# Two heads per product: masked scores times v, and inverse times sum, in a fused recurrent-attention kernel

**Trace summary.** One profiled execution on the slowest core, in us unless ns is written; L12 is line 12 of the kernel. 1 busy time (PEld: TensorE's weight loads), 2 busy tenths in 40 slices (PEclk: granted clock), 3 DMA queues, 4 the chain that ended last, 5 costly groups with the idle time before them and its releaser, 6 DMA issues.

```text
span 854.3 us, 30420 instructions
## 1 busy us (share of the span) xinstructions
PE 778.7 (91%) x13477; PEld 721.5 (84%) x13477; DVE 509.4 (60%) x754; ACT 387.6 (45%) x521; POOL 363.5 (43%) x815
## 2 busy tenths in 40 slices
PE   4869888888999997788799999999999999999998
PEld 4767777777888886777688999999999999999998
DVE  5987567556657653323258469633796247853485
ACT  2223433433344434343356267721777118661285
POOL 5288888888888888885002100112002120030200
PEclk9899999999999997889999999999999999999999
DMA  8999789587596644643251010100101001110001
GB/s 112 154 140 145 113 115 132 107 115 121 107 122 111 134 96 94 169 74 68 72 166 34 1 38 19 47 1 1 38 19 47 1 1 38 30 36 1 1 0 47
DMA packets 255326, 61.23 MB, mean 72 GB/s; under 512 B 245568, under 2 KB 250588, under 8 KB 255196
## 3 DMA queue, kind: packets, MB, share of 16 engines
q1 hardware_dynamic: 183548, 46.83, 29.4%
q10 hardware_dynamic: 71648, 12.46, 10.4%
HBM read 45.10 MB, written 14.16 MB: 69 GB/s over the span
## 4 chain that ended last, share of the span: by engine, by line
PE 80%; issue 6%; SPq 4%; DVE 3%; ACT 3%; DMA 2%; ACTq 1%; DVEq 0%
PE p L1069 42%; PE p L710 15%; PE p L872 4%; PE p L809 4%; PE p L819 3%; PE p L1161 3%; PE p L838 2%; SPq L288 2%; PE p L732 2%; PE p L776 2%; PE p L857 2%; PE p L796 1%; DMA stage<-in_w_dram 1%; ACT s_sb L491 1%; SPq L265 1%
## 5 line engine op out<-in xcount | busy, mean ns | idle before, releaser
L458 POOL TENSOR_TENSOR t_half<-t_half,prod 128x30 f32<-128x30 f32 (+4 forms) x360 | 143.2, 398 | 28.2
L455 POOL TENSOR_TENSOR prod<-t_half,t_pair 128x30 f32<-128x30 f32 (+4 forms) x360 | 140.2, 389 | 28.2
L1384 POOL TENSOR_TENSOR big<-stage,big 128x1024 fp32r<-128x1024 f32 x12 | 28.8, 2400 | 236.8 <-DVE stage L1324 236.8
L1069 PE MATMUL p<-xs,w 128*128 128x384 f32 x560 | 110.1, 335 | 0.0
L1069 PE MATMUL p<-wsg_hi,big 128*128 128x384 f32 x384 | 98.6, 335 | 1.9 <-ACT stage L1223 1.5
L1069 PEld LDWEIGHTS p<-xs,w 128*128 128x128 f32 x560 | 98.5, 188 | 0.3
L1069 PE MATMUL p<-wo,big 128*128 128x320 f32 x576 | 87.3, 309 | 0.0
L1069 PEld LDWEIGHTS p<-wo,big 128*128 128x128 f32 x576 | 85.3, 188 | 1.2 <-issue 1.2
L1069 PEld LDWEIGHTS p<-wsg_hi,big 128*128 128x128 f32 x384 | 69.5, 188 | 2.8 <-ACT stage L1223 2.2
L1394 POOL TENSOR_TENSOR tmp<-xs 128x768 f32<-128x768 f32 x8 | 14.6, 1850 | 118.0 <-DVE big L1288 118.0
L627 DVE TENSOR_TENSOR ar_sb<-p,mask 128x512 f32<-128x512 f32 x24 | 16.6, 691 | 70.5 <-PE p L809 70.5
(11 more groups left out here) (153 smaller groups left out, 1626.5 us busy)
## 6 DMA issues: line engine op xcount, KB each, us to landing
t_pair<-m_scratch SPq DMA_DIRECT2D x24, 256.0 KB, 4.3
vp<-in_v_dram ACTq DMA_DIRECT2D x96, 40.0 KB, 4.0
raw_r<-in_r_dram SPq DMA_DIRECT2D x48, 80.0 KB
x_scratch<-y_t ACTq DMA_DIRECT2D x48, 80.0 KB
out_dram<-stage SPq DMA_DIRECT2D x11, 320.0 KB, 2.3
m_scratch<-n_t SPq DMA_DIRECT2D x48, 64.0 KB, 3.1
t_scratch<-t_half SPq DMA_DIRECT2D x24, 128.0 KB
t_sb<-t_scratch SPq DMA_DIRECT2D x48, 64.0 KB
```

The source lines that it names most:

```text
L455: pool.tensor_tensor(p_v, mine[:, 0:m, s:s + 1].to_broadcast([P, m, n]), pivot[:, s:s + 1, s + 1:C].to_broadcast([P, m, n]), ALU.mult).the ...
L458: pool.tensor_tensor(mine[:, 0:m, s + 1:C], mine[:, 0:m, s + 1:C], p_v, ALU.add).then_inc(elim, 1)
L1069: last = pe.matmul(out_of(p, half), l, r, start=step == 0 and first, stop=step == steps - 1 and not part)
L1384: pool.tensor_tensor(dst, src, hi.bitcast(F32), ALU.subtract).then_inc(sem_, 1)
```

**Timings so far.**

| what | value |
|---|---|
| time, median of 3 runs | 857.72 us (856.74 to 860.2) |
| span of the profiled execution | 854.3 us |
| PE busy | 778.7 us (91%), 13477 records |
| DVE busy | 509.4 us (60%) |
| ACT busy | 387.6 us (45%) |
| chain that ended last, whole span | PE 80%, issue 6% |
| chain from 60 to 440 us | transposes L710 31.2%, issue 12.4%, L732 5.0%, L776 4.7%, L796 3.3% |

**Task.**

```python
def _attn_ref(r, k, v, w, a, b):
    B, H, S, D = r.shape                       # 4, 8, 768, 40
    state = np.zeros((B, H, D, D), dtype=np.float32)
    for t in range(S):
        y[:, :, t] = np.einsum('bhd,bhde->bhe', rt, state)
        Sa = np.einsum('bhde,bhe->bhd', state, at)
        state_decay = state * wt[:, :, None, :] - np.einsum('bhd,bhe->bhde', Sa, bt)
        state = state_decay + np.einsum('bhd,bhe->bhde', vt, kt)
    return y
...
# y, as (B, S, H*D), goes through two gated feed-forward layers (_moe_ref, then _moe2_ref)
```

**Change tried.** The product of masked scores and v (L732) and the product of inverse and sum (L796) take two heads at once: 16 matmuls of 80 columns each in place of 32 of 40, with the two heads' stationary or moving blocks side by side. The first now holds K=32 rows and 64 stationary columns, the second K=64 rows and 32 stationary columns. The sum lies in both banks of `p0`; of each pair's 64 x 80 result only the two diagonal blocks count, and `x_sb` is zero elsewhere. In place of one ACT copy of 128 x 320, ACT copies two pieces of 32 x 320 and DVE two more. Since the sum now also uses the bank into which r is transposed, PE waits for the copies of that bank (`r_out`) before the sum's first product, no longer before the product with the inverse, and the transposes of r move ahead of the product L872. `n_t` is laid out by side, its ring goes from 10 to 9, and its store goes out in four DMAs per unit in place of two.

```diff
@@ -15,7 +15,7 @@
 def attention_memory(nc, stage):
 
     P, C, H, D, HP = 128, 32, 8, 40, 64
-    RE, RA, RN, RK, RR, RV = 12, 11, 10, 12, 2, 2
+    RE, RA, RN, RK, RR, RV = 12, 11, 9, 12, 2, 2
     RAW = H * 2 * HP
     t = Tensors()
     with ExitStack() as ctx:
@@ -41,12 +41,12 @@
         t.e_t = sb("e_t", [P, RE, 4, 2, 2, C])
         t.a_t = sb("a_t", [P, RA, 4, 2, 2, C])
         t.kb_n = sb("kb_n", [P, RK, 2, 4, 2, D])
-        t.n_t = sb("n_t", [P, RN, 8, 2, C])
+        t.n_t = sb("n_t", [P, RN, 2, 4, 2, C])
         t.r_t = sb("r_t", [P, RR, 2, 4, 2, 2, 2, C])
-        t.t_sb = sb("t_sb", [P, 2, 2, 2, 4, C])
+        t.t_sb = sb("t_sb", [P, 2, 2, 2, 2, 2, C])
         t.t_half = sb("t_half", [P, 2, C // 2, C])
         t.vp = sb("vp", [P, RV, 2, H, HP])
-        t.x_sb = sb("x_sb", [P, H, D])
+        t.x_sb = sb("x_sb", [P, 2, H, D])
         t.z = sb("z", [P, 2, H, HP])
         t.s_sb = sb("s_sb", [P, 2, 8, 2, D])
         t.vp_t = sb("vp_t", [P, 8, P])
@@ -195,6 +195,7 @@
         x_full, s_full, p_full, z_full = sem("x_full"), sem("s_full"), sem("p_full"), sem("z_full")
         vt_full, ar_full, y_full = sem("vt_full"), sem("ar_full"), sem("y_full")
         w_moved, kbn_out, r_out = sem("w_moved"), sem("kbn_out"), sem("r_out")
+        x_moved = sem("x_moved")
         x_out, s_out, p_out, vt_out = sem("x_out"), sem("s_out"), sem("p_out"), sem("vt_out")
         k_scaled, b_scaled, a_scaled, n_done = sem("k_scaled"), sem("b_scaled"), sem("a_scaled"), sem("n_done")
         ar_done, z_added, z_done, y_done = sem("ar_done"), sem("z_added"), sem("z_done"), sem("y_done")
@@ -257,6 +258,13 @@
             return e_scan[:], w_one
 
         SIDES = [(be, bi) for be in range(2) for bi in range(2)]
+        PAIRS = H // 2
+        x_psum = p0[:, :, 0:H * D].rearrange("p b (h d) -> p b h d", d=D)
+
+        def own(x, t, h2):
+
+            rows = slice(t * HP + h2 * C, t * HP + (h2 + 1) * C)
+            return x[rows].rearrange("p b (n x) d -> p b n x d", x=2)[:, :, :, h2]
 
         def load_half(eng, src, n, half, s):
             hs = slice(4 * half, 4 * half + 4)
@@ -324,7 +332,7 @@
                 load(a, "a", pair, a_in)
 
             def load_set(g):
-                sp.wait_ge(m_out, 64 * (g + 1))
+                sp.wait_ge(m_out, 128 * (g + 1))
                 for half in range(2):
                     sp.dma_start(t_pair[half * HP:(half + 1) * HP, g % 2], in_scratch(m_pairs, g)).then_inc(m_in, 16)
 
@@ -335,10 +343,10 @@
                     sp.wait_ge(n_done, 2 * u + 2)
                     if g >= 2 and at == 0:
                         sp.wait_ge(m_in, M_IN[g - 1])
-                    for be in range(2):
-                        n0 = be * C + at * 16
-                        sp.dma_start(in_scratch(m_pairs, g)[n0:n0 + 16].rearrange("n s t -> s n t"),
-                                     n_t[be * HP + C:be * HP + 2 * C, u % RN].rearrange("p j x t -> p (j x) t")).then_inc(m_out, 16)
+                    for be, bi in SIDES:
+                        n0 = bi * 2 * 16 + (2 * at + be) * 8
+                        sp.dma_start(in_scratch(m_pairs, g)[n0:n0 + 8].rearrange("n s t -> s n t"),
+                                     n_t[be * HP + C:be * HP + 2 * C, u % RN, bi].rearrange("p j x t -> p (j x) t")).then_inc(m_out, 16)
                     pair = u // 2 + 2
                     if u in (0, 2, 4):
                         next_w(pair)
@@ -369,10 +377,10 @@
                     if g >= 2:
 
                         sp.wait_ge(p_full, first_chunk(g - 1))
-                    for be, bi in SIDES:
-                        q = 2 * be + bi
-                        sp.dma_start(t_sb[q * C:(q + 1) * C, g % 2].rearrange("p u c q t -> p (u c q) t"),
-                                     in_scratch(t_pairs, g)[be * C:(be + 1) * C].rearrange("(n x) s t -> x s n t", x=2)[bi]).then_inc(t_in, 16)
+                    for bi, h2 in SIDES:
+                        q = 2 * bi + h2
+                        sp.dma_start(t_sb[q * C:(q + 1) * C, g % 2].rearrange("p u e c j t -> p (u e c j) t"),
+                                     in_scratch(t_pairs, g)[bi * C:(bi + 1) * C].rearrange("(n x) s t -> x s n t", x=2)[h2]).then_inc(t_in, 16)
                     if g + 2 < SETS:
                         load_set(g + 2)
                 if u is not None and u >= R_LAG and u % 2 == 1 and u // 2 + 2 < NU // 2:
@@ -434,6 +442,7 @@
             pool.wait_ge(mask_step, 5)
             pool.memset(z[:], 0.0).then_inc(blank, 1)
             pool.memset(vp[:], 0.0).then_inc(blank, 1)
+            pool.memset(x_sb[:], 0.0).then_inc(blank, 1)
             pool.memset(r_t[:], 0.0).then_inc(blank, 1)
 
             for g in range(SETS):
@@ -484,7 +493,8 @@
                 u, c = unit(s), chunk(s - LAG)
                 if c is not None:
                     act.wait_ge(x_full, c + 1)
-                    act.activation(x_sb[:].rearrange("p n d -> p (n d)"), p0[:, 0, 0:8 * D], ACT.Copy).then_inc(x_out, 1)
+                    for h2 in range(2):
+                        act.activation(own(x_sb[:], 0, h2), own(x_psum, 0, h2), ACT.Copy).then_inc(x_out, 1)
                     act.wait_ge(s_full, c + 1)
                     if c >= 2:
                         act.wait_ge(y_full, c - 1)
@@ -513,7 +523,7 @@
                 if s == 0:
                     load_side(k, "k", 1, k_in)
                 if 5 <= s < 5 + RV:
-                    act.wait_ge(blank, 3)
+                    act.wait_ge(blank, 4)
                     load_v(s - 5)
                 if 0 < s and s % 2 == 1 and s // 2 + 2 < HEAD:
                     act.wait_ge(k_full, s + 1)
@@ -619,6 +629,10 @@
                     dve.scalar_tensor_tensor(out=a_t[:, u % RA].rearrange("p n b c t -> p (n b c t)"), in0=p2[:, 0], scalar=-1.0,
                                              in1=e_t[:, u % RE].rearrange("p n b c t -> p (n b c t)"), op0=ALU.mult,
                                              op1=ALU.mult).then_inc(a_scaled, 1)
+                if c is not None:
+                    dve.wait_ge(x_full, c + 1)
+                    for h2 in range(2):
+                        dve.tensor_copy(own(x_sb[:], 1, h2), own(x_psum, 1, h2)).then_inc(x_moved, 1)
                 n = wsg_tile(s)
                 if n is not None and n < TT - 1:
                     low_wsg(n)
@@ -683,10 +697,10 @@
                     dve.wait_ge(g_full, u + 1)
                     if u >= RN:
                         dve.wait_ge(x_full, last_use(u - RN) + 1)
-                        dve.wait_ge(m_out, (u - RN + 1) * 32)
+                        dve.wait_ge(m_out, (u - RN + 1) * 64)
                     for be in range(2):
                         rows = slice(be * HP, (be + 1) * HP)
-                        dst = free(n_t[rows], (u % RN) * 512, [[C, 2], [2 * C, 8], [1, C]])
+                        dst = n_t[rows, u % RN].rearrange("p b j x t -> p b (j x) t")
                         dve.tensor_tensor(dst, free(p1[rows], be * C, [[512, 2], [2 * C, 8], [1, C]]),
                                           free(mask[rows], 0, [[0, 2], [0, 8], [1, C]]), ALU.mult).then_inc(n_done, 1)
                 if un is not None:
@@ -716,21 +730,22 @@
             for s in STEPS:
                 u, c, cy, un = unit(s), chunk(s - LAG), chunk(s - LAG - 1), unit(s + 1)
                 if c == 0:
-                    pe.wait_ge(blank, 3)
+                    pe.wait_ge(blank, 4)
                 if c is not None:
                     par = c % 2
                     pe.wait_ge(scanned, 2 * min(s + 1, NU))
                     if c:
                         pe.wait_ge(z_added, c)
+                    pe.wait_ge(r_out, 2 * min(max(s - R_LAG, 0), NU))
                     pe.wait_ge(v_in[c % RV], 64 * (c // RV + 1))
                     pe.wait_ge(n_done, 2 * units_of(c)[1] + 2)
-                    for h in range(H):
-                        uh = units_of(c)[h // 4]
+                    for n in range(PAIRS):
+                        uh, at = units_of(c)[n // 2], 2 * par + n % 2
                         for be, bi in SIDES:
-                            quad = slice((2 * be + bi) * C, (2 * be + bi + 1) * C)
                             rows = slice(be * HP, be * HP + C)
-                            pe.matmul(p0[quad, 0, h * D:(h + 1) * D], n_t[rows, uh % RN, par * 4 + h % 4, bi, :], vp[rows, c % RV, bi, h, 0:D],
-                                      start=h == 0, stop=False, skip_group_check=True)
+                            pe.matmul(p0[bi * HP:(bi + 1) * HP, be, n * 2 * D:(n + 1) * 2 * D],
+                                      n_t[rows, uh % RN, bi, at].rearrange("p x t -> p (x t)"), vp[rows, c % RV, bi, 2 * n:2 * n + 2, 0:D],
+                                      start=n == 0, stop=False, skip_group_check=True)
                 n = wsg_tile(s)
                 if n is not None:
                     pe.wait_ge(gm.raw_in[1], 16)
@@ -771,9 +786,9 @@
                     for h in range(H):
```

(37 more changed lines are left out.)

**Predicted.** The prediction took the recurrence to be bound by PE's order of small products, with stalls no engine explains. Its terms, -12 +3 +10 -9, gave about -8 us: 849 us, range 838 to 859.

**Outcome.** Slower: a run takes 2.8% more time than it did.

The changed kernel takes 884.3 us (883.87 to 884.67 in the runs compared) against 858.96 us (the kernel before, four runs): ratio 1.0283, 95% interval 1.0221 to 1.0345. It is slower by 25 us, and the forecast was 849 us. A fourth run of the changed kernel took 1487.6 us, far from the other three and for a reason that is not known, and is not compared.

The account below looks back on a forecast made before the run.

Parts of the forecast that it names:

- In steps with a unit the moved transposes hide it.: New wait on the r bank ahead of the sum: no cost claimed in steps that have a unit.
- the forecast of the last seven steps: Steps 25 to 31, nothing between transposes and sum: PE waits about 1.4 us each, 9 to 10 us in all.
- The pace of issue and not of columns: Masked scores times v: records every 12 ns, so half as many save 0.4 to 0.6 us per chunk, some 12 us.
- 3 us allowed for the a-times-state product on two column blocks in place of four: a-times-state product: alternating between two column blocks instead of four was allowed to cost 3 us.
- The product with the inverse gains nothing on the chain: Product with the inverse: it halves, but what follows waits for the state's copy after the z transposes, so no gain.
- The copies of the sum: ACT's two copies, about 0.88 us, should hide inside the z transposes' 1.04 us, with DVE's two running beside them.
- Fewer instructions shorten the stalls: PE in a full step: 14% fewer records shrink issue stalls if they come from supplying instructions; counted at 7 to 10 us.

**Why the prediction was wrong.**

The main cause: the change makes PE wait for ACT's copies of the transposed r before the first product of every chunk's sum, because the sum now uses the bank that r is transposed into. ACT makes those copies late, behind the copy of v's transposes and four DMA issues. PE stood idle there for 33.2 us (0.4 us before), and its granted clock fell from 0.97 to 0.88 between the first chunk and the last unit. With this wait and the moved transposes alone, and nothing paired, the kernel took 886.7 us; with everything paired and only the four DMA issues moved behind the copies, 856.7 us, where the changed kernel took 884.3 us.

- **The failed step: "In steps with a unit the moved transposes hide it."** The prediction put the new wait at nothing in these steps and at 9 to 10 us in the seven without a unit. PE's product of 1.9 us between the transposes and the wait was to cover ACT's copies; what ACT does before them was left out. ACT's program at that point held a 1.0 us copy and four DMA issues that took 1.8 to 3.7 us together. Measured: 18.4 us where nothing was charged, and 14.9 us in the seven last steps, 33.2 us in all. With the four issues behind the copies it was 2.0 and 10.3 us: the forecast of the last seven steps holds only for that order.
- **The clock was not in the sum.** PE's busy time over the 24 chunks grew by 19 us, with 60 us more at 1.2 GHz. Most of it went with the wait: up to the last unit the clock was 0.90 with the early wait and nothing paired, and 0.96 with everything paired and the wait shortened. Only in the last steps, where 1.5 us of wait per step stayed, it did not come back (0.81, against 0.88 in the kernel before). The Trainium skill, "TensorE: Matmul & The Clock Gate", HAM oscillation, tells of a kernel whose PE waits for a DMA between its K tiles and starts every next tile at the lower clock. The traces agree so far that the clock was low more often where PE waited more often, 105 us against 44 us.
- **"The pace of issue and not of columns", 12 us for the scores product: wrong.** 64 records of 40 columns took 0.79 us; 32 records of 80 columns take 0.76 to 0.78 us, or 24 ns each where it was 12. The product itself gained 1.4 us over all chunks at nearly the same clock (22.2 to 20.8 us), not 12 us. What the pairing does save is stalls, below.
- **3 us allowed for the a-times-state product on two column blocks in place of four: about right.** It took 23.2 us with the wait shortened and 21.5 us in the kernel before. In the changed kernel, at the lower clock, it took 26.8 us.
- **The product with the inverse gains nothing on the chain: right, and a little worse.** The copies of the sum did not hide wholly behind the transposes of the state: DVE's two, at 493 ns each, ended last, and PE waited 0.38 us behind the transposes in one step of about 16 us. Over all chunks this wait rose from 2.3 to 4.3 us.
- **Fewer instructions shorten the stalls: right in kind, too small.** It was put at 7 to 10 us. Stalls over 0.3 us inside products fell from 41.7 to 12.0 us, each ending a little more than a microsecond after an instruction packet. That PE had run out of instructions fits this, but no run shows it by itself. At a nearly equal, short wait, pairing took the kernel from 868.7 to 856.7 us, 12 us. In the changed kernel the longer wait took it all.
- **GpSimd was left out.** It inverts, in twelve sets back to back of about 30 us each, the blocks that the product with the inverse needs. With the wait shortened, its lines held over 70% of the chain of waits, PE stood idle for 21.8 us ahead of that product, and the kernel came out level with the one before. With two copies per set moved from GpSimd to ACT as well, it took 852.9 us, 0.6 to 1.3% less than the kernel before the change on the same chip (ratio 0.9868 to 0.9943). This gain lies at the edge of what the runs can tell from the kernel without the relief (0.9938 to 1.0011).

**What to carry to other kernels.**

When a change moves a wait to an earlier place, read the program of the engine that is waited for, in its own order and with its DMA issues: ACT was 45% busy, and yet 3 us late. Count the instructions of a stretch of very small products as well as their time, since a 16 KB packet held only 127 records with their weight loads here. And when PE becomes faster, look at once for the engine without a gap, here GpSimd: it may take the gain, though the runs here show that only at the edge of their noise.

**What the runs showed of the hardware.**

- Four DMA issues on ACT took between 1.8 and 3.7 us, depending on the moment, and ACT began its next copies only behind them (0.10 us after the last one in the step shown).
- Small float32 products, four at a time on different parts of the array and with K=32, took the same time for 64 records of 40 columns as for 32 records of 80 (0.79 and 0.78 us at the least).
- PE's clock took on only its two levels, 1.2 and 2.4 GHz, and was at the lower one for 44 us of the chunks before and 105 us after, with PE 91% busy over the span in both.
- PE stopped in the middle of small products, 43 times for 0.3 to 2.2 us in the kernel before, each time until 1.2 to 1.9 us after the end of a 16 KB instruction packet. There were 106 such packets for its 13,477 products with as many weight loads.
